# The causal mask of a fused attention and expert kernel moved from TensorE to VectorE, and the first batch's weight splits moved back

## The diff under test

The mask matmul is left out. A bf16 table of masks is made by GpSimd in the first batch, and VectorE's maximum pass becomes one custom operation that adds the mask to the scores of PSUM, writes the negated sum to SBUF and takes the minimum of it; ScalarE's exponential then works in place in SBUF with scale -1. A score bank is free after VectorE's pass and not after the exponential. In the first batch the low parts of w_in's u half and of w_spatial are made behind stage 1's last step and behind the last normalization, two copies of stage 1 go from VectorE to ScalarE, and TensorE's products are reordered so that the v products fill the steps and the u products come behind them.

```diff
-WS_ORDER, WS_AT = (4, 0, 1, 2, 3), {8: (4,), 9: (0, 1)}
+WS_AT = {9: (0, 1)}
-        identr, causal, causalr, causal_last (float32)
+        masks = sb("causal_masks", [P, 512 + LAST + 512], BF16)
+        def mask3(w):
+            i, n = W3[w][0], width3(ORDER3[W3[w][0]])
+            return masks[:, 0:n] if ORDER3[i] == NT - 1 else masks[:, 1024 + LAST - n:1024 + LAST]
...
 (GpSimd)
-                    link(nc.gpsimd.tensor_copy(identr[:], ident[:]))
-                    link(nc.gpsimd.tensor_copy(causalr[:], causal[:]))
+                    link(nc.gpsimd.memset(masks[:], 0.0))
+                    link(nc.gpsimd.tensor_copy(masks[:, 512 + LAST + 512 - P:512 + LAST + 512], causal[:]))
...
 (ScalarE)
+                    if first and m < 2:
+                        act.wait_ge(s1_t, 2 * m + 2)
+                        nc.scalar.copy(pt[:, 0, 2 * P:4 * P], bank[:, 3, 0:2 * P]).then_inc(s1_h2, 1)
+                    high_w_spatial(NT - 1)          # behind the first batch's relu_v(NT - 2)
-                    nc.scalar.activation(p3[:, w % P3_SLOTS, 0:n], scored3(w), ACT.Exp, bias=neg3[:, w % 4:w % 4 + 1],
-                                         scale=1.0, accum_out=sum3[:, i % 2, es[0]:es[0] + 1]).then_inc(s3_ex, 1)
+                    p = p3[:, w % P3_SLOTS, 0:n]
+                    nc.scalar.activation(p, p, ACT.Exp, bias=neg3[:, w % 4:w % 4 + 1], scale=-1.0,
+                                         accum_out=sum3[:, i % 2, es[0]:es[0] + 1]).then_inc(s3_ex, 1)
...
 (VectorE, in the steps m of stage 1 and behind them)
-                            if first and at[k] == m:
+                            if first and at[k] == m and half:
                                 low_w_in(half, k)
-                    if first:
-                        for t in WS_AT.get(m, ()):
-                            low_w_spatial(t)
+                if first:
+                    for k in range(KT):
+                        low_w_in(0, k)
                 low_x(NT - 1)
                 for i in range(NT - 2):
                     stats_v(i)
                 if first:
-                    low_w_spatial(2)
+                    for t in range(3):
+                        low_w_spatial(t)
...
                 low_vn_last()
+                if first:
+                    low_w_spatial(NT - 1)
...
-                    nc.vector.tensor_reduce(neg3[:, w % 4:w % 4 + 1], scored3(w), AX.X, ALU.max, negate=True
-                                            ).then_inc(s3_mx, 1)
+                    nc.vector.tensor_tensor_reduce(out=p3[:, w % P3_SLOTS, 0:n], in0=scored3(w), in1=mask3(w), scale=-1.0,
+                                                   scalar=3.0e38, op0=ALU.add, op1=ALU.min,
+                                                   accum_out=neg3[:, w % 4:w % 4 + 1]).then_inc(s3_mx, 1)
...
 (TensorE)
+                        if first and i == 0:
+                            pe.wait_ge(s_wlo, KT + k + 1)
-                    if 2 <= n < ND1 - 2:
+                    if 2 <= n < ND1 - 2 + first:
                         for k in (0, 1) if n % 2 == 0 else (2, 3):
                             v_product(n // 2 - 1, k)
-                    if n >= ND1 - 2:
+                    if n >= ND1 - 2 and not first:
                         u_product(n - (ND1 - 2))
...
-                        pe.wait_ge(s3_ex, U3 * b + last_reader3(w) + 1)
+                        pe.wait_ge(s3_mx, U3 * b + last_reader3(w) + 1)
-                    nc.tensor.matmul(to, identr[:], mask[:], start=False, stop=True, skip_group_check=True).then_inc(s3_sc, 1)
+                    last.then_inc(s3_sc, 1)
```

More of the change, by code:

```diff
@@ L215, in build @@
         vn_last = sb("vn_last", [P, DM], F32, at + 8 * DM)
+        v_first = sb("v_of_first_tile", [P, H, D], F32, at + 12 * DM)
         base = sb("bias_base", [P, 2 * P], F32, at + 8 * DM)
+        causal = sb("causal", [P, P], F32, at + 8 * DM)
         o_sb = sb("o_sb", [P, 2, DM], F32, at)
@@ L221, in build @@
         v_step = sb("v_minus_v_of_tile_above", [P, NT - 1, H, D], F32)
-        v_first = sb("v_of_first_tile", [P, H, D], F32)
         diag = sb("keys_up_to_query", [P, P], F32)
@@ L499, in tables @@
                                                  pattern=[[-1, P]], channel_multiplier=1))
-                    link(nc.gpsimd.tensor_copy(causalr[:], causal[:]))
+                    link(nc.gpsimd.memset(masks[:], 0.0))
+                    link(nc.gpsimd.tensor_copy(masks[:, 512 + LAST + 512 - P:512 + LAST + 512], causal[:]))
                     for odd in range(2):
-                        link(nc.gpsimd.tensor_copy(causal_last[D * odd:D * odd + D], causal[0:LAST, 0:LAST]))
+                        link(nc.gpsimd.tensor_copy(masks[D * odd:D * odd + D, 512:512 + LAST], causal[0:LAST, 0:LAST]))
                 elif part == 2:
@@ L985, in low_w_spatial @@
             def low_w_spatial(t):
-                dve.wait_ge(s_whi, 2 * KT + WS_ORDER.index(t) + 1)
+                dve.wait_ge(s_whi, 2 * KT + t + 1)
                 r = rows(t)
@@ L1011, in copy_pt1_second @@
                     if m < 2:
+                        if first:
+                            return
                         dve.wait_ge(s1_t, NG1 * b + 2 * m + 2)
@@ L1154, in max3 @@
                         dve.wait_ge(s3_ex, U3 * b + w - 3)
+                    if w >= P3_SLOTS:
+                        i0, es0 = W3[w - P3_SLOTS]
+                        g = max(g for g in range(NG3) if i0 == G3[g][0] and es0[0] in G3[g][1])
+                        dve.wait_ge(s3_t, NG3 * b + g + 1)
                     dve.wait_ge(s3_sc, U3 * b + w + 1)
-                    nc.vector.tensor_reduce(neg3[:, w % 4:w % 4 + 1], scored3(w), AX.X, ALU.max, negate=True
-                                            ).then_inc(s3_mx, 1)
+                    n = width3(ORDER3[W3[w][0]])
+                    nc.vector.tensor_tensor_reduce(out=p3[:, w % P3_SLOTS, 0:n], in0=scored3(w), in1=mask3(w), scale=-1.0,
+                                                   scalar=3.0e38, op0=ALU.add, op1=ALU.min,
+                                                   accum_out=neg3[:, w % 4:w % 4 + 1]).then_inc(s3_mx, 1)
                 def top2_a(part):
@@ L1478, in u_product @@
                         pe.wait_ge(s2_u, 8 * b + i - 3)
-                    elif first:
-                        pe.wait_ge(s_wlo, 2 * KT)
                     if i == 4:
@@ L1500, in row @@
                     n = m - first
-                    if 2 <= n < ND1 - 2:
+                    if 2 <= n < ND1 - 2 + first:
                         for k in (0, 1) if n % 2 == 0 else (2, 3):
                             v_product(n // 2 - 1, k)
-                    if n >= ND1 - 2:
+                    if n >= ND1 - 2 and not first:
                         u_product(n - (ND1 - 2))
                     values1(m)
-                for k in range(KT):
+                for k in range(2 if first else 0, KT):
                     v_product(NT - 2, k)
-                for i in range(2 - first, 5):
+                for i in range(0 if first else 2, 5):
                     u_product(i)
@@ L1525, in spatial_full @@
                         if first:
-                            pe.wait_ge(s_ones, 1)
-                            pe.wait_ge(s_wlo, 2 * KT + NT + 1)
+                            pe.wait_ge(s_wlo, 2 * KT + NT - 1)
                     for t in range(NT - 1):
@@ L1537, in spatial_last @@
                         pe.wait_ge(s1_vll, b + 1)
+                        if first:
+                            pe.wait_ge(s_wlo, 2 * KT + NT + 1)
+                            pe.wait_ge(s_ones, 1)
                     nc.tensor.matmul(bank[:, i % 4, 0:HALF], vn_lo[:, t, P * dt:P * dt + P], ws_hi[:, t, c],
@@ L1596, in scores3 @@
                             for k3 in (k3_hi, k3_lo):
[L1597 to L1602, removed]
-                    nc.tensor.matmul(to, identr[:], mask[:], start=False, stop=True, skip_group_check=True).then_inc(s3_sc, 1)
+                                last = nc.tensor.matmul(bank[:, at + c0 // 512, 0:ks.stop - c0], q3[:, e, columns],
+                                                        k3[:, e, ks], start=(e == es[0] and k3 is k3_hi),
+                                                        stop=(e == es[-1] and k3 is k3_lo))
+                    last.then_inc(s3_sc, 1)
                 def transpose3(g):
@@ L1628, in values3 @@
                     if i >= NT - 2 and es[0] == 2:
-                        pe.wait_ge(s3_ex, U3 * (b + 1) if i == NT - 1 else U3 * b + U3 - 2)
+                        pe.wait_ge(s3_mx, U3 * (b + 1) if i == NT - 1 else U3 * b + U3 - 2)
                     if g % 2:
@@ L1670, in row @@
                     if more and m == ND3 - 3:
-                        pe.wait_ge(s3_ex, U3 * (b + 1))
+                        pe.wait_ge(s3_mx, U3 * (b + 1))
                         scores1(b + 1, 0)
```

## The program it belongs to

```python
# stage 1a: windowed attention, 8 heads of 64, window 128, linear bias
scores = q @ k.T / 8 + bias;  attn = softmax(where(mask, scores, -1e9));  x = attn @ v
# stage 1b and 2: spatial gating
h = relu(x @ w_in);  u, v = split(h);  v_n = (v - mean) / sqrt(var + 1e-6)
x = u * (w_spatial @ v_n + b_spatial)  @ w_out
# stage 3: attention by 4 experts, two of them chosen for each token
logits = x @ w_gate;  w = softmax over the top 2
for e in range(4):
    q, k, v = x @ wq[e], x @ wk[e], x @ wv[e]
    scores = q @ k.T / 8
    scores = where(causal, -1e9, scores)      # causal = strictly above the diagonal
    out += (w of e) * softmax(scores) @ v @ wo[e]
```

## The kernel as it stood

| what | value |
|---|---|
| median of 3 runs (lowest to highest) | 496.59 us (496.43 to 498.74) |
| profiled execution, its time and its span | 497.73 us, span 494.9 us |
| TensorE matmuls busy | 479.7 us, 97% of the span |
| VectorE, ScalarE, GpSimd busy | 321.6, 267.5, 214.3 us |
| chain that ended last | PE 89%, DVE 6%, POOL 2% |
| maxima of stage 3 (L1156, VectorE) | x72, 33.9 us, mean 511 ns |
| exponentials of stage 3 (L822, ScalarE) | x72, 39.1 us, mean 548 ns |
| bias pass of stage 1 (L933, VectorE, custom operation) | 128x256: x96, mean 418 ns; 128x128: x32, mean 284 ns |
| mask matmuls of stage 3 (L1603) | x72 |
| last q and k split of the first batch's stage 3 (L1253, VectorE) | starts at 118.66 us, lasts 1.00 us |

### One profiled run, no edit

One profiled execution on the slowest core, in us unless ns is written; L12 is line 12 of the kernel. 1 busy time (PEld: TensorE's weight loads), 2 busy tenths in 40 slices (PEclk: granted clock), 3 DMA queues, 4 the chain that ended last, 5 costly groups with the idle time before them and its releaser, 6 DMA issues.

```text
span 494.9 us, 10744 instructions
## 1 busy us (share of the span) xinstructions
PE 479.7 (97%) x3866; PEld 413.6 (84%) x3866; DVE 321.6 (65%) x1177; ACT 267.5 (54%) x820; POOL 214.3 (43%) x378
## 2 busy tenths in 40 slices
PE   8688999999999999999999999999999999999997
PEld 5466899999876689999886789999886679999985
DVE  7899765267778855337678865336677975335683
ACT  5667472246666644335666654335666663335563
POOL 4485438223344526742253525760343442461341
PEclk9999999999999999999999999999999999999999
DMA  7928520003201072002311063002211000000111
GB/s 224 322 62 229 188 86 0 1 2 100 77 12 44 2 198 90 1 1 50 107 34 43 2 179 110 1 1 49 86 45 54 1 1 2 1 1 10 40 44 53
DMA packets 33511, 31.63 MB, mean 64 GB/s; under 512 B 6002, under 2 KB 24434, under 8 KB 33460
## 3 DMA queue, kind: packets, MB, share of 16 engines
q1 hardware_dynamic: 33460, 30.97, 21.1%
HBM read 23.88 MB, written 4.72 MB: 58 GB/s over the span
## 4 chain that ended last, share of the span: by engine, by line
PE 89%; DVE 6%; POOL 2%; issue 1%; ACT 1%; POOLq 0%; DVEq 0%
PE bank L1370 18%; PE bank L1372 17%; PE bank L1371 17%; PE bank L1597 6%; PE bank L1357 6%; PE bank L1435 6%; PE bank L1615 5%; PE bank L1637 5%; PE bank L1397 3%; DVE ring L933 3%; PE bank L1376 1%; PE bank L1377 1%; PE bank L1603 1%; POOL ring L539 1%; DVE ring L944 1%
## 5 line engine op out<-in xcount | busy, mean ns | idle before, releaser
L539 POOL TENSOR_SCALAR ring<-ring,r 128x128 f32<-128x128 f32 x144 | 64.4, 460 | 80.4 <-DVE r L953 80.1
L625 POOL TENSOR_SCALAR p<-p,r,wgt 128x128 f32<-128x128 f32 (+3 forms) x64 | 38.6, 616 | 90.0 <-DVE wgt_last L1202 49.0
L653 ACT ACTIVATE ring<-ring,neg 128x128 f32<-128x128 f32 x144 | 56.7, 396 | 25.4 <-DVE ring L944 20.6
L822 ACT ACTIVATE p<-bank,neg 128x128 f32<-128x128 f32 (+4 forms) x72 | 39.1, 548 | 34.9 <-DVE neg L1156 34.8
L933 DVE CUSTOM_DVE_ANT_0 ring<-bank,bias 128x256 f32<-128x256 f32 (+1 forms) x128 | 43.6, 384 | 7.2 <-PE bank L1357 6.8
L1357 PE MATMUL bank<-k,q 64*128 64x256 f32 (+2 forms) x320 | 38.9, 371 | 2.8 <-DVE neg L933 2.8
L589 POOL TENSOR_TENSOR g_lo<-uT,g_hi 128x288 fp32r<-128x288 f32 x32 | 27.0, 867 | 29.7 <-ACT g_hi L784 29.6
L1370 PE MATMUL bank<-x_hi,w_in_hi 128*128 128x288 f32 x128 | 38.3, 299 | 0.0
L1370 PE MATMUL bank<-g_hi,w_c_hi 128*128 128x288 f32 x128 | 38.3, 299 | 0.0
L1372 PE MATMUL bank<-g_hi,w_c_lo 128*128 128x288 f32 x128 | 37.8, 296 | 0.0
L1371 PE MATMUL bank<-g_lo,w_c_hi 128*128 128x288 f32 x128 | 37.8, 296 | 0.0
(11 more groups left out here) (195 smaller groups left out, 1466.0 us busy)
## 6 DMA issues: line engine op xcount, KB each, us to landing
v_in<-v SPq DMA_DIRECT2D x16, 256.0 KB, 3.5
out<-o_sb SPq DMA_DIRECT2D x16, 256.0 KB, 2.0
q<-qT SPq DMA_DIRECT2D x15, 256.0 KB, 4.8
k<-kT SPq DMA_DIRECT2D x15, 256.0 KB, 5.2
v_minus_v_of_tile_above<-v SPq DMA_DIRECT2D x9, 256.0 KB, 3.7
w_in_raw<-w_in SPq DMA_DIRECT2D x4, 512.0 KB, 7.0
w_cat_raw<-wcat SPq DMA_DIRECT2D x1, 1544.0 KB, 7.0
w_spatial_raw<-wsT SPq DMA_DIRECT2D x1, 1152.0 KB, 9.7
```

The source lines that it names most:

```text
L539: last = nc.gpsimd.tensor_scalar(p, p, r1[:, i % 2, h:h + 1], 0.0, ALU.mult, ALU.add)
L625: nc.gpsimd.tensor_scalar(p, p, r3[:, i % 2, e:e + 1], by, ALU.mult, ALU.mult).then_inc(s3_sd, 1)
L653: nc.scalar.activation(x, x, ACT.Exp, bias=neg1[:, u % SLOTS1:u % SLOTS1 + 1], scale=-1.0, accum_out=sum1[:, i % 2, h:h + 1]).then_inc(s1_ ...
L822: nc.scalar.activation(p3[:, w % P3_SLOTS, 0:n], scored3(w), ACT.Exp, bias=neg3[:, w % 4:w % 4 + 1], scale=1.0, accum_out=sum3[:, i % 2, e ...
```

## On the chip

Run time stayed within half a per cent, down by 0.22%.

The changed kernel takes 496.71 us (median of 20 runs, 495.50 to 497.29) against 497.61 us for the kernel before in the same runs: a ratio of 0.9978, 95% interval 0.9969 to 0.9987. It is faster by about 1 us, 0.2%, where 491.3 us, with a range from 487.5 to 495.5, was forecast from a start of 496.6 us (the median of the first three of these 20 runs of the kernel before). The profiled execution took 496.05 us, with a span of 494.2 us against 494.9 before.

The account below looks back on a forecast made before the run. TensorE was taken as the bound (matmuls fill 97% of the span, 89% of the chain that ended last); 496.6 - 7.9 + 1.9 + 0 = 490.6, with more lost to waits not yet in the trace 491.3 us, range 487.5 to 495.5.

Parts of the forecast that it names:

- what comes back as waits in stage 3: Stage 3: 0.3 to 0.5 us a batch lost at the first transposes and similar places, 1.9 us in the sum.
- waits that the trace didn't show yet: Allowance for some more time lost to waits, taking the sum from 490.6 to the predicted 491.3 us.
- What a mask matmul costs TensorE: Stage 3 scores: leaving out each mask matmul frees 0.06 + 0.05 = 0.11 us, 72 x 0.11 = 7.9 us.
- The place it named: Stage 3's first transposes wait for VectorE's last split of q and k; 0.3 to 0.5 us a batch, similar places included.
- such a subtraction for the transposes alone: First transposes of stage 3: VectorE's last split ended at 119.66 us, TensorE not yet a microsecond behind.
- What VectorE and ScalarE pay: Stage 3: VectorE's custom pass takes the plain maximum's time, plus 82 ns per accumulator read, 5.9 us in four batches.
- way to the other side: Stage 3: longer VectorE pass and in-place exponential cost TensorE 0.35 us in 32 steps, 11 us: 499.5 us; slower by over 0.5%: 0.07.
- The first batch: Stages 1 and 2: the ended wait is offset by a stall returning in stage 2; counted as nothing, within 1 us.
- the 1.85 us wait at the end of stage 1: First batch: TensorE stood idle 1.85 us behind VectorE's splits; the move ends that wait.

## Afterwards

### Why the prediction was wrong

Measured were 0.9 us less by the medians (ratio 0.9978, 0.9969 to 0.9987), forecast 5.3 us. The step that failed is the size of what comes back as waits in stage 3: 1.9 us in the sum, and 0.7 us more for waits that the trace didn't show yet, where the runs show 5.5 us. The main cause: in stage 3 TensorE is only just the bound. With the mask matmul left out and VectorE's and ScalarE's work untouched, stage 3 of the four batches got 2.87 us shorter together, while issuing that matmul twice made it 6.59 us longer. More than half of what TensorE saves comes back as waits behind a chain of VectorE and ScalarE, even when their work is what it was.

- What a mask matmul costs TensorE. The prediction read 0.06 us to the next matmul plus 0.05 us by which that one is slowed, 0.11 us, 7.9 us in all. Issued twice it costs 0.092 us each, 6.6 us in all, so the 7.9 us are 1.3 us, or 20%, too much. Where TensorE didn't wait, 0.11 us is right: four units of scores got 0.45 us longer with the matmul twice and 0.45 us shorter without it. But ahead of the first product with w_o in each batch two more matmuls cost 0.04 us at most and not 0.22, which is 0.8 of the 1.3 us. There TensorE waited already in the kernel before: behind the mask matmul the product starts 0.26 us later and not 0.06, for VectorE's low part of its input (timeline of batch 2):

```profile
355.10 0.42 DVE L1234 TENSOR_TENSOR zt<-bank,zt 128x256 fp32r<-128x256 f32 x1 [0.91 <-ACT zt L836]
...
355.32 0.22 PE L1603 MATMUL bank<-causalr,identr 128*128 128x128 f32 x1
355.58 0.50 PE L1370 MATMUL bank<-w_o_hi,zt 128*128 128x512 f32 x1
```

- What comes back. The prediction said "I take 0.3 to 0.5 us a batch as lost there and in similar places", 1.9 us in the sum. This is the term that failed: 6.6 less 2.87 us, 3.7 us, come back with the other engines unchanged (0.9 us a batch), if a matmul left out saves TensorE what one more costs it. Another 1.8 us (2.87 less 1.05) are the difference to the kernel with the custom pass and the exponential in place; that their longer ways are the cause is argued, as no run had one of the two alone. That is 5.5 us, 1.4 us a batch. The place it named (the first transposes, behind the last split of q and k) was one link too late: the wait came at the seventh of the eight products that make q and k, which writes into the PSUM bank of the fifth and so needs VectorE's low part of k out of it, 0.5 us in each batch. A second one, 0.3 to 0.4 us in each batch, came at the first product with w_o. That the first is one link of a longer chain showed when VectorE's 1.1 us of choosing experts were moved behind the maxima: the wait for k went away, only 0.8 us were gained, and the first transposes then waited, as the prediction had them.
- Why reading the waits did not warn. In the kernel before, TensorE's list of waits is nearly empty in stage 3, and so it looked like the bound with room to give. A nearly empty list doesn't say by how much TensorE is last at each meeting, and it left out the 0.2 us at the first product with w_o, as the modelled ends of the matmuls cover them. At the seventh product the low part of k started at 341.60 us and lasted 0.92 us, so it was ready at 342.52 us; TensorE came at 342.75. VectorE's lead was 0.23 us, and four plus two mask matmuls ahead of that point were worth 0.6 us. The prediction made such a subtraction for the transposes alone, where it found under a microsecond. The rows of the kernel before, batch 2:

```profile
340.43 0.36 ACT L822 ACTIVATE p<-bank,neg 128x128 f32<-128x128 f32 x1
340.77 0.79 ACT L799 CAST k_hi<-bank 64x288 fp32r<-64x288 f32 x2
341.60 0.92 DVE L1258 TENSOR_TENSOR k_lo<-bank,k_hi 64x288 fp32r<-64x288 f32 x2 [0.32 <-ACT k_hi L799]
342.69 0.22 PE L1603 MATMUL bank<-causalr,identr 128*128 128x128 f32 x1
342.75 0.35 PE L1370 MATMUL bank<-g_hi,w_c_hi 128*128 128x288 f32 x1
```

- What VectorE and ScalarE pay. The prediction counted 82 ns for each accumulator read, 5.9 us on VectorE. The 72 passes with their reads take 34.6 us of VectorE together, and the maxima took 33.9: the read starts together with the next pass, and the four first passes take 0.92 us against 0.87. (VectorE's whole busy time went from 321.6 to 320.9 us, but two copies left it as well.) What the chain pays is on ScalarE: from the first exponential to the low part of k it is 1.73 us and was 1.53 us. The exponential of 128 columns takes 394 ns out of SBUF and 364 ns out of PSUM, that of 576 columns 776 and 741 ns. But that is the smaller part: exponential to exponential it is 0.40 us against 0.36, and from the second one to ScalarE's next copy 0.50 us against the 0.34 us of the rows above, in all four batches. Why that step grew by 0.16 us isn't shown. The page "VectorE: DVE Perf Modes" of the Trainium skill, in its section on the TRN2 errata, gives ScalarE a fixed term of 224 cycles at 1.2 GHz for SBUF sources and 172 for PSUM sources, which is an estimate of 43 ns for the difference; the trace agrees in its sign and in that it doesn't grow with the width, and 30 to 35 ns are measured. The prediction's sum left this term out; it named the exponential only in its way to the other side.

```profile
340.19 0.39 ACT L825 ACTIVATE p<-p,neg 128x128 f32<-128x128 f32 x1
...
340.69 0.80 ACT L806 CAST k_hi<-bank 64x288 fp32r<-64x288 f32 x2
```

- The way to the other side. The prediction had TensorE wait 0.35 us in each of 32 steps, 11 us (496.6 less 7.9 plus 11 would be 499.7 and not 499.5 us). The two waits that the trace lists anew in stage 3 come once each in a batch and not in every step, 3.4 us together (2.1 and 1.3).
- The first batch. It counted as nothing, within 1 us, and these terms held: the 1.85 us wait at the end of stage 1 went, GpSimd's memset of the mask table took 1.00 us (0.66 us later at 33 us, forecast 0.7), and 2.3 us came back before the fifth spatial product, as the w_spatial tile's work stood ahead of the gate products. Stage 3 of that batch starts 0.69 us later. With the splits moved alone the kernel took 497.05 us, ratio 0.9994 (0.9976 to 1.0013).

The budget from the profiles, whose spans differ by 0.7 us: 0.69 us later into the first stage 3, 1.05 us gained in the four of them, and 0.4 us gained between them. Of these, the way from the end of the first stage 3 to the start of the second, mostly batch 1's stage 1, is 0.5 us shorter (74.58 against 75.07 us), and the later two together are 0.1 us longer. The traces of the splits alone and of the mask part alone show the shorter one as well, 74.69 and 74.57 us; its cause stays open.

### What to carry to other kernels

Before taking work off the engine that the profile calls the bound, go to each place where it meets another engine and subtract: when was the partner ready, when did the bound engine come. The smallest lead caps the gain up to that place, and then the next one does. Where it is cheap, do the opposite experiment too: twice the work gave 0.092 us an instruction and half of the picture, leaving it out gave 0.040 us, and the two together say that the engine is near the balance point. And work moved behind a stage has to be followed to the end of that engine's queue: 3 us put off at 47 us stopped TensorE at 72 us for longer than they had before.

### What the runs showed of the hardware

The granted clock of TensorE can fall by half for a few microseconds behind an idle stretch in which it had nothing to do but wait. The kernel with the moved splits alone, in windows of 2 us (us, busy with instruction counts by engine, granted clock, DMA share, GB/s):

```profile
70.00:72.00 2.00, 0.58 (x5) 0.34 (x3) 2.00 (x6) 0.52 (x2) 0.00 (x0) 1.00 0.00 0
72.00:74.00 2.00, 1.24 (x8) 1.24 (x9) 2.00 (x7) 1.26 (x4) 0.75 (x1) 0.90 0.00 0
74.00:76.00 2.00, 2.00 (x10) 2.00 (x10) 0.75 (x2) 0.26 (x1) 2.00 (x4) 0.50 0.00 0
76.00:78.00 2.00, 2.00 (x14) 2.00 (x13) 1.35 (x2) 0.44 (x1) 1.93 (x3) 0.75 0.00 0
78.00:80.00 2.00, 2.00 (x17) 2.00 (x17) 1.05 (x2) 0.43 (x1) 0.72 (x2) 1.00 0.00 0
```

TensorE idled 2.18 us up to 72.76 us, ran at 1.00 (2.4 GHz) until 73.6 us, and then at 0.50 (1.2 GHz) for about 3 us; the windows with values between are averages over both. The 288-column matmuls start 0.24 us apart and not 0.13, and from the product behind the wait to the first scores matmul TensorE takes 36.10 us, 1.5 us more than the 34.63 of the changed kernel. With the mask part alone the fall comes at 50 us (0.52 and 0.63 in two windows), behind the 1.8 us wait that stands there in the old order. The profiled executions of the kernel before and of the changed one, with the same waits, have 1.00 there. Of the eight profiled executions of all kernels four have such a fall. That the same program has it in some executions and not in others is read from the mean clocks, and it is part of the scatter: the kernel before, run again beside the experiments, took 496.78 us (median of 12 runs) at a mean clock of 1.000 and 497.65 us (23 runs) below it, the changed one 496.07 us (6) and 497.03 us (14). At like clocks the change is worth 0.6 to 0.7 us. The page "TensorE: Matmul & The Clock Gate" of the Trainium skill, Part 1, says that this gate was seen at half and at full rate only, 1.2 and 2.4 GHz, that the low one is the default and activity lifts it, and that the phase in which a kernel's start meets it changes from run to run. The 0.50 and 1.00 of these windows agree.

The start of the program differs between the profiled executions too. Five matmuls of 512 columns on a zeroed tile, at about 6 us, take 2.2 us together in the profiles of the kernel before, of the changed one and of the one without mask matmuls, most of them 0.43 us apart. In the other five profiles they take 1.4 us, most of them 0.23 us apart. The granted clock is listed as 1.00 there in all of them, so it doesn't show this factor of two. The four profiles with the fall are among the five with the short start, which partly evens out the two. Since the kernel before and the changed one share the long start and neither has a fall, their two profiles can be compared.

VectorE slowed down beside GpSimd. The four low parts of w_cat's v columns, 260 columns each, took 1.44 us together in the changed kernel, ahead of the gate products. Put behind the first four gate products, while GpSimd worked on the low parts of the gate, they took 3.51 us, 628 to 1036 ns each (VectorE; changed kernel, then the one with these splits later):

```profile
72.63 1.44 DVE L1138 TENSOR_TENSOR w_cat_lo<-w_cat_raw,w_cat_v_hi 128x260 fp32r<-128x260 f32 x4
```

```profile
73.28 3.51 DVE L1142 TENSOR_TENSOR w_cat_lo<-w_cat_raw,w_cat_v_hi 128x260 fp32r<-128x260 f32 x4
```

In the kernel with these splits later TensorE's second wait of 0.9 us stands behind them. That GpSimd is the reason was not isolated.
